# Transposing the attention probabilities by 64-query halves instead of by old and new keys alone

## The diff under test

Each head of a tile was transposed in two instructions: 104 old keys of 104 queries, and 128 new keys of 128 queries. Now there are four: old keys of queries 0 to 63, old keys of queries 64 to 103, new keys of queries 0 to 63, new keys of queries 64 to 127. Queries 0 to 63 lie on rows 0 to 63 of the array and queries 64 to 127 on the others, and the two halves go to two PSUM banks. Four heads share a pair of banks: one holds 4 x 128 columns, one 4 x 104. The semaphore of the transposes is raised twice per tile instead of four times, the product with the values waits for both copies of a group of four heads, and the copies move a little in the program order of ScalarE and VectorE. In a first tile there are 16 transposes of 64 queries where there were 8 of 128, and with old keys 32 where there were 16.

```diff
@@ -119,7 +121,7 @@
-        probT = sb("probT", [P, PAIRS, 512], where=am)
+        probT = sb("probT", [P, H * KEYS + OLD], where=am)
@@ -258,13 +259,35 @@
+        def half_of(j):
+            return (j + j // 2) % 2
+
+        EARLY, LATE = 2 * QH, OLD_LATE + QH
+
+        def turned_head(t, j, i):
+            width = LATE if half_of(j) else EARLY
+            return PT(t, j)[:, i * width:(i + 1) * width]
+
         def turned_to(t, j):
-            both = probT[:, j, 0:2 * KEYS]
-            return both.rearrange("p (i k) -> p i k", i=2)[:, :, OLD:KEYS] if first_of_batch(t) else both
+            four = probT[:, j // 2 * HH * KEYS:(j // 2 + 1) * HH * KEYS].rearrange("p (i k) -> p i k", i=HH)
+            if half_of(j):
+                return four[:, :, EARLY + (OLD_LATE if first_of_batch(t) else 0):KEYS]
+            return four[:, :, 0:QH if first_of_batch(t) else EARLY]
...
@@ -509,28 +532,35 @@
-            def turn(t, j):
-                pe.wait_ge(exp_done, H * t + 2 * j + 2)
-                turn_bank(t, j)
-                for i in range(2):
-                    head, at = prob[:, t % 2, 2 * j + i, :], i * KEYS
+            def turn(t, f):
+                turn_bank(t, 2 * f)
+                turn_bank(t, 2 * f + 1)
+                early, late = (2 * f, 2 * f + 1) if half_of(2 * f) == 0 else (2 * f + 1, 2 * f)
+                for i in range(HH):
+                    pe.wait_ge(exp_done, H * t + HH * f + i + 1)
+                    head = prob[:, t % 2, HH * f + i, :]
+                    to_early, to_late = turned_head(t, early, i), turned_head(t, late, i)
                     if not first_of_batch(t):
-                        pe.transpose(PT(t, j)[0:OLD, at:at + OLD], head[0:OLD, 0:OLD], ident[0:OLD, 0:OLD])
-                    last = pe.transpose(PT(t, j)[:, at + OLD:at + KEYS], head[:, OLD:KEYS], ident[:, :])
+                        pe.transpose(to_early[0:OLD, QH:2 * QH], head[0:QH, 0:OLD], ident[0:QH, 0:QH])
+                        pe.transpose(to_late[0:OLD, 0:OLD_LATE], head[QH:OLD, 0:OLD], ident[QH:OLD, QH:OLD])
+                    pe.transpose(to_early[:, 0:QH], head[0:QH, OLD:KEYS], ident[0:QH, 0:QH])
+                    last = pe.transpose(to_late[:, OLD_LATE:OLD_LATE + QH], head[QH:P, OLD:KEYS], ident[QH:P, QH:P])
                 last.then_inc(tr_done, 1)
 
             def pv(t):
                 slot = t % RING
                 pe.wait_ge(v_in[slot], v_landed(t))
                 for j in range(PAIRS):
-                    pe.wait_ge(*copied(t, j))
+                    if j % 2 == 0:
+                        pe.wait_ge(*copied(t, j))
+                        pe.wait_ge(*copied(t, j + 1))
...
@@ -703,7 +733,7 @@
             def copy_t0(t, j):
-                act.wait_ge(tr_done, PAIRS * t + j + 1)
+                act.wait_ge(tr_done, HALVES * t + j // 2 + 1)
@@ -763,8 +793,8 @@
                     exp_of(t + 1, 0)
+                    exp_of(t + 1, 1)
                     copy_t0(t, 0)
-                    exp_of(t + 1, 1)
                     copy_t0(t, 2)
@@ -946,14 +976,14 @@
             def copy_t1(t, j):
-                dve.wait_ge(tr_done, PAIRS * t + j + 1)
+                dve.wait_ge(tr_done, HALVES * t + j // 2 + 1)
@@ -1094,11 +1124,10 @@
                     turn_inverse(t)
+                    copy_t1(t, 1)
                     score(t + 1, 3)
-                    copy_t1(t, 1)
-                    score(t + 1, 4)
                     copy_t1(t, 3)
-                    for i in range(HH + 1, H):
+                    for i in range(HH, H):
```

More of the change, by code:

```diff
@@ L23 @@
 BAND = PREV + P
+QH = P // 2
+OLD_LATE = OLD - QH
 HALVES = 2
@@ L129, in program @@
         wval = prob[:, :, :, :].rearrange("p s i k -> p (s i k)")[:, 2 * H * KEYS - CT * C:2 * H * KEYS].rearrange("p (t c) -> p t c", t=CT)
[L130 to L133, removed]
+        rel, loc, notloc, lt = (probT[:, i * (KEYS + GLOB):(i + 1) * (KEYS + GLOB)] for i in range(4))
+        dist, dist_first = probT[:, 4 * (KEYS + GLOB):4 * (KEYS + GLOB) + KEYS], probT[:, 1200:1200 + P]
+        key, glob, dglob = (probT[:, 1400 + i * GLOB:1400 + (i + 1) * GLOB] for i in range(3))
         attention_memory.close()
@@ L259, in v_landed, with new_keys_of, old_keys_of @@
             return 16 * sum(2 if first_of_batch(u) else 4 for u in range(t % RING, t + 1, RING))
-        def turned(t, j):
-            both = PT(t, j)[:, 0:2 * KEYS]
-            return both.rearrange("p (i k) -> p i k", i=2)[:, :, OLD:KEYS] if first_of_batch(t) else both
-        def turned_to(t, j):
-            both = probT[:, j, 0:2 * KEYS]
-            return both.rearrange("p (i k) -> p i k", i=2)[:, :, OLD:KEYS] if first_of_batch(t) else both
+        def half_of(j):
[4 more added lines that the diff above has]
+            return PT(t, j)[:, i * width:(i + 1) * width]
+        def turned(t, j):
+            width = LATE if half_of(j) else EARLY
+            four = PT(t, j)[:, 0:HH * width].rearrange("p (i k) -> p i k", i=HH)
+            if first_of_batch(t):
+                return four[:, :, OLD_LATE:LATE] if half_of(j) else four[:, :, 0:QH]
+            return four
+        def turned_to(t, j):
+            four = probT[:, j // 2 * HH * KEYS:(j // 2 + 1) * HH * KEYS].rearrange("p (i k) -> p i k", i=HH)
+            if half_of(j):
+                return four[:, :, EARLY + (OLD_LATE if first_of_batch(t) else 0):KEYS]
+            return four[:, :, 0:QH if first_of_batch(t) else EARLY]
+        def new_keys_of(head):
+            at = head * KEYS
+            return probT[:, at:at + 2 * (QH + OLD)].rearrange("p (s k) -> p s k", s=2)[:, :, 0:QH]
+        def old_keys_of(head):
+            at = head * KEYS + QH
+            return probT[0:OLD, at:at + OLD]
         @block.sync
@@ L525, in pv @@
                 for j in range(PAIRS):
-                    pe.wait_ge(*copied(t, j))
+                    if j % 2 == 0:
+                        pe.wait_ge(*copied(t, j))
+                        pe.wait_ge(*copied(t, j + 1))
                     heads = [(e, slice((2 * j + e) * D, (2 * j + e + 1) * D), slice(e * D, (e + 1) * D)) for e in range(2)]
                     for e, cols, rows in heads:
-                        last = pe.matmul(PO(t)[rows, j, :], v_new[:, slot, cols], probT[:, j, e * KEYS + OLD:(e + 1) * KEYS],
+                        last = pe.matmul(PO(t)[rows, j, :], v_new[:, slot, cols], new_keys_of(2 * j + e),
                                          start=True, stop=first_of_batch(t))
@@ L532, in pv @@
                         for e, cols, rows in heads:
-                            last = pe.matmul(PO(t)[rows, j, 0:OLD], v_old[0:OLD, slot, cols], probT[0:OLD, j, e * KEYS:e * KEYS + OLD],
+                            last = pe.matmul(PO(t)[rows, j, 0:OLD], v_old[0:OLD, slot, cols], old_keys_of(2 * j + e),
                                              start=False, stop=True)
@@ L597, in _ @@
                         qk(t + 1)
-                    for j in range(PAIRS):
-                        turn(t, j)
+                    for f in range(HALVES):
+                        turn(t, f)
                     pv(t)
@@ L605, in _ @@
                 val_part(0, 0)
-                for j in range(PAIRS):
-                    turn(last, j)
+                for f in range(HALVES):
+                    turn(last, f)
                 val_part(0, 1)
@@ L948, in score @@
                 if i == 0 and t >= 2:
-                    dve.wait_ge(tr_done, PAIRS * (t - 1))
+                    dve.wait_ge(tr_done, HALVES * (t - 1))
                 cols = slice(OLD if first_of_batch(t) else 0, KEYS)
```

## The computation

```python
scores = scale * np.matmul(q, k.transpose(0, 1, 3, 2))      # q, k, v: (2, 8, 768, 64)
rel = pos[:, None] - pos[None, :]
is_global = pos[None, :] < int(n_global)                    # 8
is_local = (rel >= 0) & (rel < int(n_local))                # 96
keep = is_global | is_local
dist = np.where(is_global & ~is_local, float(n_local), np.abs(rel).astype(np.float32))
scores = np.where(keep, scores - slopes[:, None, None] * dist[None, :, :], -1e9)
a = np.exp(scores - np.max(scores, axis=-1, keepdims=True))
a = a / (np.sum(a, axis=-1, keepdims=True) + 1e-09)
x = np.matmul(a, v)
# then _moe_ref(x) (width 512) and _moe2_ref (width 1024): both x @ W, a causal or centred
# convolution over the sequence, a sigmoid gate, and a second product
```

## The kernel as it stood

| | |
|---|---|
| time, median of 3 runs | 262.64 us (262.35 to 263.07) |
| the profiled execution's own time | 263.55 us |
| its span in the profile | 261.8 us |
| TensorE matmul busy | 256.2 us, 98% |
| TensorE weight load busy | 204.5 us, 78% |
| VectorE busy | 184.8 us, 71% |
| ScalarE busy | 148.5 us, 57% |
| attention tiles (first scores to the last product with the values) | about 26 to 91 us of the span |

### Its profile

The page is one execution under the profiler, slowest core; times in us unless marked ns, Lnnn a source line. Parts: engine busy times, 40 slices in busy tenths (PEclk is TensorE's granted clock), DMA queues, the critical chain, the costliest instruction groups (busy, mean ns, idle before and its releaser), DMA issues.

```text
span 261.8 us, 4429 instructions
## 1 busy us (share of the span) xinstructions
PE 256.2 (98%) x1526; PEld 204.5 (78%) x1526; DVE 184.8 (71%) x469; ACT 148.5 (57%) x346; POOL 46.4 (18%) x71
## 2 busy tenths in 40 slices
PE   8999999999999899999999999999999999999995
PEld 7544568989788788888888888888888888888883
DVE  0388469998999969989824969987229989990000
ACT  1061669899998755273625238964457559752100
POOL 1002156794458612000000000000000000000000
PEclk9999999999999999999999999999999999999999
DMA  6799947878895120000000000000000004004021
GB/s 199 256 355 294 305 153 220 246 209 259 230 250 164 45 78 11 0 1 3 0 0 0 0 3 0 1 0 3 0 0 0 3 0 160 0 0 163 0 111 49
DMA packets 24635, 24.67 MB, mean 94 GB/s; under 512 B 3732, under 2 KB 16532, under 8 KB 24484
## 3 DMA queue, kind: packets, MB, share of 16 engines
q1 hardware_dynamic: 23460, 23.37, 29.6%
q10 hardware_dynamic: 1152, 1.01, 1.1%
HBM read 21.03 MB, written 3.34 MB: 93 GB/s over the span
## 4 chain that ended last, share of the span: by engine, by line
PE 88%; DVE 6%; ACT 4%; issue 1%
PE ps L562 21%; PE ps L563 21%; PE ps L564 21%; PE ps L455 9%; PE ps L502 4%; PE ps L529 3%; ACT prob L702 3%; DVE prob L952 2%; PE ps L519 2%; PE ps L518 2%; PE ps L533 2%; PE ps L470 2%; PE ps L466 1%; DVE probT L959 1%; DVE g L980 1%
## 5 line engine op out<-in xcount | busy, mean ns | idle before, releaser
L702 ACT ACTIVATE prob<-prob,low 128x232 f32<-128x232 f32 (+1 forms) x96 | 44.2, 466 | 5.7 <-DVE low L952 5.3
L980 DVE SCALAR_TENSOR_TENSOR g<-xT,cw,g 128x512 f32<-128x512 f32 x48 | 35.2, 799 | 1.6 <-ACT g L737 1.6
L808 ACT ACTIVATE h<-ps 128x512 f32<-128x512 f32 x24 | 14.0, 596 | 31.2 <-PE ps L564 31.1
L952 DVE CUSTOM_DVE_ANT_0 prob<-ps,bias 128x232 f32<-128x232 f32 x80 | 28.4, 383 | 1.5 <-PE ps L502 1.5
L562 PE MATMUL ps<-gh,Wh 128*128 128x512 f32 x64 | 24.9, 389 | 0.0
L563 PE MATMUL ps<-gl,Wh 128*128 128x512 f32 x64 | 24.9, 389 | 0.0
L564 PE MATMUL ps<-gh,Wl 128*128 128x512 f32 x64 | 24.9, 389 | 0.0
L562 PE MATMUL ps<-hghA,w2h 128*128 128x512 f32 x64 | 24.9, 389 | 0.0
L563 PE MATMUL ps<-hglA,w2h 128*128 128x512 f32 x64 | 24.9, 389 | 0.0
L564 PE MATMUL ps<-hghA,w2l 128*128 128x512 f32 x64 | 24.9, 389 | 0.0
L455 PE MATMUL ps<-win,w1t 128*128 128x512 f32 x56 | 24.5, 594 | 0.0
(11 more groups left out here) (106 smaller groups left out, 553.8 us busy)
## 6 DMA issues: line engine op xcount, KB each, us to landing
q_rows<-in_q SPq DMA_DIRECT2D x12, 256.0 KB, 4.5
kW<-in_k SPq DMA_DIRECT2D x12, 256.0 KB, 5.4
v_new<-in_v SPq DMA_DIRECT2D x12, 240.0 KB
invT<-inv_turned SPq DMA_DIRECT2D x20, 128.0 KB, 3.2
out<-xT SPq DMA_DIRECT2D x5, 512.0 KB, 2.8
w<-in_w SPq DMA_DIRECT2D x8, 256.0 KB, 9.9
v_old<-in_v SPq DMA_DIRECT2D x10, 192.0 KB
prob<-in_wval SPq DMA_DIRECT2D x1, 1024.0 KB, 4.7
```

Source lines behind the costliest of these rows:

```text
L702: act.activation(part, part, ACT.Exp, scale=-1.0, bias=low[:, t % 2, i:i + 1], accum_out=total[:, t % 2, i, 0:1]).then_inc(exp_done, 1)
L808: act.activation(h_cols(m, c), pieces(HB(m), c), ACT.Relu).then_inc(relu_done, 1)
L952: dve.tensor_tensor_reduce(prob[:, t % 2, i, cols], SC(f, e)[:, i % HH // 2, cols], table, -SCALE, 3.0e38, ALU.add, ALU.min, low[:, t % 2, ...
L980: dve.scalar_tensor_tensor(out=pieces(g[:, m, :], c), in0=x_cols(m, c, tap - PAD1), scalar=cw1[:, m, tap:tap + 1], in1=pieces(g[:, m, :], ...
```

## Forecast, written ahead of the run

TensorE was taken to set the pace in tiles 1 to 6, 5.28 us each, later attention tiles as much VectorE and ScalarE. Saving 0.15 us times seven tiles, 1 us, gave 261.6 us, range 259.2 to 265.2 us.

## Timing with the edit

New time over old: 0.9949, so faster.

The kernel takes 261.11 us (median of 20 runs, 260.00 to 262.83) against 262.52 us before (median of 20 runs beside them, 261.53 to 263.47). The ratio is 0.9949, with a 95% interval of 0.9933 to 0.9966: faster by 1.4 us. The span of the profiled execution is 259.1 us, and its own time 260.86 us.

A forecast was written before the change was run, and what follows sets the result against it.

The forecast's parts named there:

- Twenty nanoseconds beside the columns: Tile's transposes: each instruction costs some 20 ns beside its columns, so 58 columns take 44 ns, a tile 1.4 us.
- The strongest way to a slower kernel: Tile's transposes: 128-column loads on half the rows take 72 ns each, 0.5 us more a tile, kernel 266.5 us.
- I expect little stall: Product with the values: waits for two copies, 0.54 to 0.64 us each, starting while the second half is transposed.
- More than this is hard to keep: Attention tiles: ScalarE's exponentials (3.7 us) and two copies (0.54 us each) fill 4.8 of 5.28 us, limiting further gain.
- The number of tiles: Attention tiles: some seven count, each likeliest 0.15 us shorter, 1 us in all; after 91 us nothing is touched.

## Looking back

### Why the prediction was right

I forecast 261.6 us in a range of 259.2 to 265.2 us, and it came to 261.1. The direction was right, and so was the place, the tiles that TensorE paced. But what TensorE saves in a tile and what is lost again in waits were both put too low, and they have opposite signs: I forecast 0.15 us kept in a tile (0.15 saved, no wait), and it was 0.25 (0.73 saved, 0.48 lost). That the sum came within 0.5 us is in part luck.

**The main cause.** The kernel is faster by 1.4 us because transposes on the two row halves of the array run side by side: 32 of them start within 0.9 us of each other, where 16 whole ones took 1.6 us. In the middle attention tiles, which TensorE paced without a gap, that brings a tile from 5.28 to 5.03 us, and the stretch from the scores of tile 1 to those of tile 8, seven tiles, from 34.67 to 33.42 us, 1.25 us. With the transposes of one row half queued behind those of the other, and all else the same, the kernel took 262.17 us, and the gain was gone. With the new order of copies and waits but whole transposes it took 264.19 us, some 1.5 us more than before.

**"Twenty nanoseconds beside the columns": mis-sized.** I took an instruction of 58 columns at 44 ns, 24 for its columns and 20 beside them, and put the tile's transposes at 1.4 us, hedged to 1.6, in case loads of 128 weight columns could not go faster than 53 ns each. They go at 30 ns, loads included. The 20 ns came from dividing the duration of a whole set of 16 scores by 16. The views of the kernel before, cut off behind the first four scores of a set, show that this duration holds a part that comes once a set:

```profile
49.17 0.66 PE L502 MATMUL ps<-kW,q_rows 64*128 64x232 f32 x4
```

```profile
25.77 0.49 PE L502 MATMUL ps<-kW,q_rows 64*128 64x128 f32 x4
```

All 16 take 1.84 and 1.16 us, so the other twelve add 1.18 and 0.67 us: 98 ns each at 232 columns and 56 ns at 128, which is 0.40 ns a column and some 4 ns beside, and 0.27 us once a set. With that, an instruction of 58 columns comes to 28 ns and a tile's transposes to 0.9 us, as measured. The scores were the right model, since neighbours among them lie on different row halves as well (in the kernel's `qk` the two heads of a pair have rows 0 to 63 and 64 to 127); their row was misread. The same 64-column transposes, on one half alone, came 0.05 to 0.07 us apart. The Trainium skill (TensorEngine Tiling (Array Packing), Key Properties) says that different tiles can load weights and multiply in parallel, and the 0.03 us from start to start agrees. The strongest way to a slower kernel, 72 ns for each 128-column load, rested on the same division (those scores follow one another at 56 ns), and was off by more than a factor of two.

TensorE's own saving in a middle tile is worked out so. The first transpose starts 1.67 us after the scores instead of 1.77, 0.10 us. From it to the product it is 1.51 us less the 0.38 us of waiting, 1.13 instead of 1.76, 0.63 us. Together that is 0.73 us, against the 0.15 us that I forecast as kept.

**"I expect little stall": the step that failed.** Of the 0.73 us 0.48 are given back: 0.38 us of wait before the product with the values, and 0.10 us in its course (1.85 us from its start to the next scores, where it was 1.75). The product must have both copies of four heads, and ScalarE and VectorE come to their copies only 2.5 us after the scores have begun, since exponentials and bias steps stand ahead in their programs. I compared durations (a copy of 0.54 us fits behind the second half of the transposes), and not the place of the copy in the program of its engine. With half of the transposes left out the tile stayed at 5.03 us and the wait rose to 0.86 us: the transposes are off the path. The wait that sets the tile is the one in the middle of the product: its second half starts 0.14 us after the end of VectorE's second copy, 4.08 us after the scores. It did so too with half of the transposes left out, and with ScalarE's first copy moved ahead of an exponential. With VectorE's first copy moved ahead, and its second thereby 0.35 us later, it was 4.43 us and the tile 5.37.

**"More than this is hard to keep": right in effect, half right in reason.** I argued from 4.8 us of work that ScalarE has in a tile. With VectorE's two copies put one behind the other, ahead of the sums, and ScalarE's first copy ahead of its second exponential, the middle tile went to 4.87 us, so 5.03 was not their capacity but their order. The capacity lies close below: VectorE was busy for 4.79 of the 4.86 us of that tile. The kernel as a whole gained nothing by it (261.02 us), since the tiles with a tap of the convolution became longer. Shortening ScalarE's path alone left 5.03 us, because VectorE's is as long. Moving VectorE's first copy ahead at the cost of the second gave 5.37 us and 262.54 us.

**The number of tiles.** I counted seven tiles at 0.15 us, and seven account for 1.25 of the 1.4 us; but five of them gained 0.22 to 0.26 us each, and the two in which a first tile is transposed gained 0.01 to 0.02 (4.68 to 4.66 us, 4.25 to 4.24). The rest is not settled: between the two profiles the later tiles differ by 1.48 us, which I put down mostly to two convolution taps that in the profile of before collided with GpSimd, and that profile was 1.0 us slower than its kernel's median. In the run with the row halves queued one behind the other the taps did not collide (0.75 and 0.76 us), and its later tiles took 21.70 us, close to the 21.47 of the change: without the collision little is left there to explain. Against that run the change gains 0.92 us in the seven tiles (34.34 and 33.42 us) and 0.23 us in the later ones, 1.15 us in all, and the medians differ by 1.06 us (262.17 and 261.11).

Not tried: both halves into one PSUM bank. What the separate banks contribute stays open.

### What to carry to other kernels

Transposes that were split over the two row halves of the array, with neighbours in the queue on different halves, took 119 ns a head instead of 204; put the halves in alternation. When a price per instruction is read from a row that holds many, take the distance between starts, or the difference of two rows with different counts, and not the duration divided by the count. When an engine that was never idle is made faster, ask next where in the other engines' programs the steps stand that it will now wait for: here two thirds of what TensorE saved were lost to waits for copies, and moving the copies, with no engine made faster, shortened the middle tile to 4.87 us, though not the kernel. Two paths of equal length must be shortened together, and one that moves a step ahead pushes another back.

### What the runs showed of the hardware that was not expected

**Matmuls of different row halves start out of the order of the queue.** With eight transposes of rows 0 to 63 queued ahead of eight of rows 64 to 127, the first of the latter started at 51.12 us, together with the fifth of the former and ahead of the sixth to eighth (51.17, 51.23, 51.29). The Trainium skill (TensorE: Matmul & The Clock Gate, The mechanism) has matmuls in strict order of start and end; the starts in this trace differ, for row halves that are disjoint, and the measurement decides. In the changed kernel, too, the fourth transpose of a head (rows 64 to 127) started at 50.70 and the third (rows 0 to 63) at 50.72. The ends in the trace are modelled and say nothing.

**A transpose of 64 columns on half the rows hides a load of 104 to 128 columns.** On one row half the starts were 0.05 to 0.07 us apart. Before the change a head's whole transposes, 232 columns, came every 0.204 us (seven heads from 51.07 to 52.50), 0.88 ns a column, and 64 columns at that price are 56 ns; so nothing is left for the load to add.

**VectorE and GpSimd held each other up, and a tap of the convolution took up to 0.94 us longer.** The timeline before the change, then after it, around the same tap of the convolution:

```profile
85.00 1.27 POOL L408 TENSOR_TENSOR xl<-xT,xh 128x512 fp32r<-128x512 f32 x1
85.14 1.69 DVE L980 SCALAR_TENSOR_TENSOR g<-xT,cw,g 128x512 f32<-128x512 f32 x1
```

```profile
83.69 0.75 DVE L1010 SCALAR_TENSOR_TENSOR g<-xT,cw,g 128x512 f32<-128x512 f32 x1
83.90 1.67 POOL L431 TENSOR_TENSOR xl<-xT,xh 128x512 fp32r<-128x512 f32 x1
```

The tap takes 0.75 us when it starts first, and GpSimd's step then 1.67 instead of 1.27; it takes 1.69 us when it starts 0.14 us after GpSimd's step, and ends 0.56 us behind that step's end (86.27 to 86.83). So the one that starts second takes longer by most of what is left of the other: the tap by 0.94 us with 1.13 us left, GpSimd's step by 0.40 us with 0.54 us left. The Trainium skill (SBUF — State Buffer, Who interferes with whom) says that only the port pair that VectorE and GpSimd share causes contention, as an exclusive lock, and that a VectorE instruction with two inputs in SBUF contends with a GpSimd instruction that reads SBUF; the rows agree, with 0.14 to 0.19 us less than a full wait. In these two profiles the taps of two tiles took 1.40 and 1.69 us before the change and 0.75 and 0.75 us after it, 1.6 us on an engine that is busy for 5.52 of 5.55 us there (83.59 to 89.14, after the change). The third tap had it the other way round, 0.75 us before (91.35) and 1.73 us after (88.96), but from the first product of the gated layer on the two profiles take nearly the same time (170.2 and 170.0 us): so little was lost to it there. The changed kernel has the collision too, and no run shows that the row halves avoid it. GpSimd waits for transfers between its steps (up to 3.3 us at once after the change), and I take this to be part of why single runs of one kernel lie up to 2.8 us apart, which no run isolates.
